# Clearing layer 2's accumulators on GpSimd instead of VectorE, and 30 unread products ahead of the gates instead of 27

## The diff under test

The three memsets of VectorE go. GpSimd clears both accumulators before the gathers of the third half block, after the results that were gathered into acc[1] have been mixed, and clears acc[0] again when block 0 has been stored. VectorE still waits for the count of cleared accumulators. Apart from that, 30 unread products run ahead of the gates instead of 27.

```diff
--- before.py
+++ after.py
@@ -508,6 +508,10 @@
             pool.wait_ge(rt_dest, 1)
             pool.wait_ge(layer1_out, 1)
             for hb in range(2 * BLOCKS):
+                if hb == 2:
+                    pool.wait_ge(x2_ready, 4)
+                    for n in range(2):
+                        pool.memset(acc[n][:, :, :], 0.0).then_inc(acc_zero, 1)
                 for tt in range(2):
                     if hb >= 2:
                         pool.wait_ge(x2_ready, (2 * (hb - 1) if hb > 2 else 0) + tt + 1)
@@ -521,6 +525,9 @@
                     pool.wait_ge(y_added, BT * E2 * (done + 1) + ADD_CREDIT)
                     for tt in range(BT):
                         pool.dma_start(out_tile(BT * done + tt), acc[done % 2][:, tt, :]).then_inc(stored, 16)
+                    if done + 2 < BLOCKS:
+                        pool.wait_ge(stored, 16 * BT * (done + 1))
+                        pool.memset(acc[done % 2][:, :, :], 0.0).then_inc(acc_zero, 1)
 
 
         @block.scalar
@@ -1005,11 +1012,6 @@
                 mix_half(hb, 2 * hb, hb, reused=False)
                 prep(1, hb, 0, hb * HALF)
             for b in range(BLOCKS):
-                if b >= 2:
-                    dve.wait_ge(stored, 16 * (b - 1) * BT)
-                else:
-                    dve.wait_ge(layer1_out, 1)
-                dve.memset(acc[b % 2][:, :, :], 0.0).then_inc(acc_zero, 1)
                 dve.wait_ge(acc_zero, b + 1)
 
                 def pair2(j, final):
@@ -1056,7 +1058,7 @@
 
             last_decays = psD[:, 2 * S - 512:2 * S]
             pe.wait_ge(warm_ready, 1)
-            unread(27, last_decays, warm[:, 0:P], warm[:, :])
+            unread(30, last_decays, warm[:, 0:P], warm[:, :])
             pe.wait_ge(sel_ready, 2)
             pe.wait_ge(signs_built, 3)
             pe.wait_ge(decay_ready, 1)
```

## The program it belongs to

```python
def reference(**kw):
    attn_out = _attn_ref(...)                 # (2, 8, 768, 40): gated state, one step per position
    x = attn_out.transpose(0, 2, 1, 3).reshape(1536, 320)
    x = _moe_ref(x=x, ...)                    # top 2 of 8 experts, relu(x @ w1) @ w2
    return _moe2_ref(x=x, ...)

def _moe2_ref(x, domain_probs, w1, w2):       # x (1536, 320), w1 (4, 320, 1024), w2 (4, 1024, 320)
    p = domain_probs / (domain_probs.sum(-1, keepdims=True) + 1e-09)
    out = np.zeros((N, D), dtype=np.float32)
    for e in range(E):
        h = np.maximum(x @ w1[e], 0.0)
        out += p[:, e:e + 1] * (h @ w2[e])
    return out
```

## The kernel as it stood

| | |
|---|---|
| times of three runs | 714.41, 716.03, 718.59 us |
| profiled execution, its span | 717.36 us, 715.5 us |
| TensorE busy | 681.7 us (95%) |
| VectorE, ScalarE, GpSimd busy | 387.2, 285.2, 99.6 us |
| chain of waits | TensorE 89%, VectorE 5% |
| clearing of acc on VectorE | 3 times, 1.125 us each, at 358.5, 477.7 and 596.9 us |
| GpSimd's memset of 128x1280 in layer 1 | 1.18 us |
| first product with the values | starts at 18.91 us |

### Profiler output for the unedited kernel

The page is one execution under the profiler, slowest core; times in us unless marked ns, Lnnn a source line. Parts: engine busy times, 40 slices in busy tenths (PEclk is TensorE's granted clock), DMA queues, the critical chain, the costliest instruction groups (busy, mean ns, idle before and its releaser), DMA issues.

```text
span 715.5 us, 11453 instructions
## 1 busy us (share of the span) xinstructions
PE 681.7 (95%) x4262; PEld 624.4 (87%) x4262; DVE 387.2 (54%) x637; ACT 285.2 (40%) x486; POOL 99.6 (14%) x141
## 2 busy tenths in 40 slices
PE   8999999999999999996399999999999999999997
PEld 7888986999999999996388998888898898888886
DVE  6577765666544754652355545555445645454422
ACT  6444624555443544551133433424324343242311
POOL 7343202522022020000602002010100001000000
PEclk8999999999999999999599999999999999999999
DMA  6345551755544658711563524234233252332001
GB/s 224 104 121 166 196 190 38 231 157 159 162 145 126 199 161 316 248 37 39 165 196 110 139 78 146 89 112 149 90 121 89 72 158 89 114 95 67 0 0 37
DMA packets 28665, 91.85 MB, mean 128 GB/s; under 512 B 4656, under 2 KB 10800, under 8 KB 28624
## 3 DMA queue, kind: packets, MB, share of 16 engines
q1 hardware_dynamic: 21328, 75.57, 34.8%
q0 software_dynamic: 3072, 10.49, 5.1%
q10 hardware_dynamic: 4224, 5.24, 2.0%
HBM read 76.87 MB, written 14.42 MB: 128 GB/s over the span
## 4 chain that ended last, share of the span: by engine, by line
PE 89%; DVE 5%; issue 2%; DMA 2%; ACT 1%; POOL 1%; DVEq 0%; SPq 0%; ACTq 0%; POOLq 0%
PE pY L1268 13%; PE pY L1270 12%; PE pY L1269 12%; PE pH L1253 9%; PE pH L1254 9%; PE pH L1255 9%; PE pH L1260 4%; PE pH L1258 4%; PE psYa L1140 3%; PE psS L1075 2%; PE pH L1204 1%; PE pT L1230 1%; PE psYa L1160 1%; PE psL L1183 1%; PE psD L1094 1%
## 5 line engine op out<-in xcount | busy, mean ns | idle before, releaser
L619 ACT ACTIVATE h_hi<-pH 128x512 fp32r<-128x512 f32 x160 | 95.6, 598 | 276.1 <-PE pH L1260 272.0
L940 DVE SCALAR_TENSOR_TENSOR h_lo<-pH,h_hi 128x512 fp32r<-128x512 f32 x160 | 110.4, 691 | 162.4 <-ACT h_hi L619 157.2
L1268 PE MATMUL pY<-w_hi,h_hi 128*128 128x320 f32 x608 | 189.2, 311 | 4.0 <-DVE h_lo L940 3.5
L1269 PE MATMUL pY<-w_lo,h_hi 128*128 128x320 f32 x608 | 187.5, 308 | 0.0
L1270 PE MATMUL pY<-w_hi,h_lo 128*128 128x320 f32 x608 | 187.5, 308 | 0.0
L1253 PE MATMUL pH<-x_hi,w_hi 128*128 128x512 f32 (+3 forms) x324 | 123.8, 382 | 3.5 <-issue 2.1
L1268 PEld LDWEIGHTS pY<-w_hi,h_hi 128*128 128x128 f32 x608 | 114.1, 188 | 12.8 <-issue 7.5
L739 DVE TENSOR_TENSOR w_lo<-stage,w_hi 128x1024 fp32r<-128x1024 f32 (+1 forms) x80 | 108.5, 1358 | 27.9 <-ACT w_hi L546 27.7
L1254 PE MATMUL pH<-x_lo,w_hi 128*128 128x512 f32 (+3 forms) x324 | 121.0, 373 | 0.0
L1255 PE MATMUL pH<-x_hi,w_lo 128*128 128x512 f32 (+3 forms) x324 | 120.5, 372 | 0.0
L1269 PEld LDWEIGHTS pY<-w_lo,h_hi 128*128 128x128 f32 x608 | 114.1, 188 | 3.3
(11 more groups left out here) (215 smaller groups left out, 642.8 us busy)
## 6 DMA issues: line engine op xcount, KB each, us to landing
stage<-in_w SPq DMA_DIRECT2D x40, 640.0 KB, 4.0
stage<-in_w SPq DMA_DIRECT2D x40, 512.0 KB, 3.5
stage<-in_w SPq DMA_DIRECT2D x40, 256.0 KB, 3.8
results_by_slot<-acc ACTq DMA_DIRECT2D x8, 640.0 KB, 3.4
results_by_slot<-X SPq DMA_DIRECT2D x8, 640.0 KB, 8.2
qk<-in_qk_t SPq DMA_DIRECT2D x16, 240.0 KB
kv<-in_kv_n SPq DMA_DIRECT2D x8, 480.0 KB
og<-in_o_n SPq DMA_DIRECT2D x2, 960.0 KB, 6.5
```

What stands on the lines that cost most here:

```text
L619: act.activation(HH[s % 2][:, :], pH[s % 2][:, :], ACT.Relu).then_inc(hh_done[layer], 1)
L940: dve.scalar_tensor_tensor(out=HL[s % 2][:, :], in0=pH[s % 2][:, :], scalar=0.0, in1=f32(HH[s % 2][:, :]), op0=ALU.max, op1=ALU.subtract). ...
L1268: pe.matmul(y[:, 0:XD], hh, wh, start=(f == 0), stop=False)
L1269: pe.matmul(y[:, 0:XD], hh, wl, start=False, stop=False)
```

## A guess before measuring

TensorE is busy 95% of the span, so the change was taken to pay only where TensorE stands still or runs slowly. 716.0 - 1.6 - 2.8 = 711.6, with 712.0 us taken as likeliest, range 710.2 to 715.4.

## Measured

About level: a run takes 0.2% less time than it did.

The changed kernel took 714.77 us (median of 19 runs, 712.02 to 717.3) against 716.03 us before (19 runs, 714.41 to 718.59). The ratio is 0.998 with a 95% interval of 0.9971 to 0.9989: faster by 0.2%, a third of what was forecast. The profiled execution has a span of 712.9 us against 715.5. That of the kernel before took 717.36 us, 1.3 us above its median, so the two traces differ by 2.6 us where the medians differ by 1.3.

The account below looks back on a forecast made before the run.

Parts of the forecast that it names:

- 1.6 us from the clearing: Layer 2, starts of blocks 1 and 2: without VectorE's memset TensorE's wait for h_lo goes, about 1.6 us at both together.
- 2.8 us from the clock at the start: Start, from 11.86 us to the first values product: a kept clock takes about 2.8 us off 7.05 us.
- VectorE's memset lay on the path at blocks 1 and 2 of layer 2 and not at block 0: Layer 2: the 1.12 us memset delays h_lo at blocks 1 and 2; at block 0 h_hi ends later, nothing won.
- GpSimd's memsets cost nothing: GpSimd's memset, 1.18 us in layer 1, runs where GpSimd idles; gathers it delays are read over 15 us later.
- The three products end near 10.1 us and delay nothing: Start: three more products at about 0.23 us each end near 10.1 us, before the gates at 10.26.
- The early fall of the clock, at about 11.4 us, was typical: Start: clock falls to 0.50 at about 11.5 us until 18.1; some of three earlier runs may not have had it.
- its way to 720 us: GpSimd's memset at 354 us slows VectorE's splits, the clock's fall moves into a longer stretch: 720 us; slower 0.04.

## Review

### Why the forecast was right on the clearing and wrong on the clock

The kernel was forecast at 712.0 us, 4 us or 0.6% faster than before, as the sum of 1.6 us from the clearing and up to 2.8 us from the clock at the start. It came out at 714.77, 1.3 us or 0.2% faster. **The cause of the measured gain is the clearing of the accumulators on GpSimd; the three unread products and the clock at the start brought nothing that can be measured at the end, and by the medians took part of the gain back.** The step of the forecast that failed is the second term: that three more products delay nothing, and that the 2.8 us of a kept clock reach the end. The clearing alone, with the products left at 27, gave 713.81 us (ratio to the kernel before 0.9959, interval 0.9943 to 0.9975). The products alone, with the clearing left on VectorE, gave 717.04 us against 716.35 (1.0008, 0.9995 to 1.002). Both together are at 0.998 (0.9971 to 0.9989), which just overlaps with the clearing alone.

**VectorE's memset lay on the path at blocks 1 and 2 of layer 2 and not at block 0: right.** At blocks 1 and 2 ScalarE's h_hi was ready before the memset ended, h_lo came late and TensorE waited. Without the memset TensorE has no such wait in either place. At block 0 nothing was won: there h_lo waited for h_hi in both kernels.

**1.6 us for the two: too small.** The same instructions of both traces show 1.2 us at block 1 and 1.0 at block 2, 2.2 in all; the kernel with the clearing alone shows 1.2 and 1.0. The term was read from the idle time of 0.78 us that the profile prints ahead of TensorE's product at block 2. But a product is printed as 0.40 us long while the next one starts 0.23 us after it, so its printed end hides part of the wait. From start to start the gap was 1.37 us at block 1 (478.64 to 480.01) where 0.23 is normal: 1.1 us lost. Block 1 was also taken to be like block 2, and it was the larger of the two (0.98 us of printed idle time in a trace of the kernel with 30 products and the clearing on VectorE).

**GpSimd's memsets cost nothing: right.** They took 2.27 us for two and 1.17 us for one. The first pair was done at 355.96 us, ahead of VectorE's first h_lo of layer 2 at 359.89, and the third at 482.72 us, over 110 us before block 2. GpSimd was not idle at the first place in the kernel before: there its next four gathers ran from 350.65 us. They now wait for VectorE and for the clears and start at 356.12, but VectorE reads what they bring only at 378.66. VectorE's two x_lo splits beside the first pair took 0.85 us in both traces, so they were not slowed. The Trainium skill (SBUF — State Buffer, section "Who interferes with whom") says that a VectorE instruction with at most one SBUF input, outside the 2-port modes, does not contend with GpSimd; a split reads PSUM and one SBUF tile, and the 0.85 us agree.

**The three products end near 10.1 us and delay nothing: wrong in three of four traces.** That took 0.23 us for each product from the end of one profile. In four traces with 30 products they ended at 10.04, 10.70, 11.23 and 11.43 us, and with 27 at 9.38 and 9.91, while the gates' inputs are ready at 10.1 to 10.2 us in all of them. How soon the products, which are slower at first, reach 0.23 us each differs from execution to execution. In the changed kernel's trace they pushed the gates back by 1.1 us. With 36 products instead of 27 and nothing else changed, the gates came at 12.40 us and the kernel took 718.0 us (1.0027, 1.0011 to 1.0042). The Trainium skill (TensorE: Matmul & The Clock Gate, section "What's actually happening") says that the monitor behind the gate runs freely and does not start over with the kernel, so that the point of the rise varies between runs, by about 500 ns either way. That it varies agrees with these ends, but they alone are 1.39 us apart, which is more than that figure.

**The early fall of the clock, at about 11.4 us, was typical: wrong.** It was read from a single execution. With the same 27 products, the trace of the kernel with the clearing alone had the fall more than a microsecond later and its values started at 17.38 us instead of 18.91. Half of the 2.8 us was already there without any added product. The other runs of the kernel before point the same way: of the 41 timed beside the experiments, ten had a mean granted clock of 0.980 or 0.981, as the profiled one had (0.980), and took 717.28 us or more, as it did (717.36); the other 31 had 0.983 to 0.987 and took 716.54 us or less.

**A kept clock takes 2.8 us off the start: right; that this reaches the end: wrong.** With the three products alone VectorE was 2.75 us ahead of the kernel before at 97.7 us, and 0.20 us behind it at 114.3. In between stands the routing, which assigns tokens to experts: TensorE runs 16 unread products, waits for VectorE, computes the tokens' ranks, runs 22 more unread products, and then inverts the assignment. In six of the seven traces on record the clock was full up to the 16; in five of them nothing else had been put ahead of the ranks. There TensorE stood 2.53 to 2.54 us, whether the 16 had begun at 94.3 or at 96.5 us, and in four of the five the clock fell. The 22 products then took 6.9 to 7.7 us instead of 5.3, on the chain. In the kernel before's trace the clock had fallen earlier, from about 97 us on, under the 16: they filled the wait (0.9 us idle) and the 22 ran at full clock. By these traces the lead was lost because the fall came behind the wait and not ahead of it, and not because the attention ended early; why it came ahead of it in that one trace no run shows. In the changed kernel's own trace a lead of 1.65 us at 98.8 us was 0.03 at 114.1. The forecast had named a fall that merely moves into a longer stretch as its way to 720 us; this is such a move, and it took 1.6 us. (Two small slips in its working: the ratio of 1.61 to 2.93 takes 3.2 us off 7.05, not 3.1, and the clock was low until 18.2 us, not 18.1.)

Filling the idle time with ten more products kept the clock at 1.00 and the 22 at 5.27 us in its trace. That fits, but as the same idle time was once followed by no fall, one trace does not prove it. The median stayed at 714.82 us all the same, and the trace has a new stop of 2.29 us whose cause is open. Running 11 instead of 22 let the inversion start 1.7 us earlier and gave 712.73 us (0.9955, 0.9939 to 0.9972); in its trace the clock stayed up in the routing, so only part of that, 0.9 us from the ranks to the inversion, is shown to come from the fewer products.

What stays open: how much the three products cost. By themselves they added 0.7 us to the median, and the changed kernel's median is 1.0 us above that of the clearing alone, but that they cost nothing is excluded only for nine added products.

### What to carry to other kernels

When a clear or another chore stands ahead of the first instruction of a block on an engine that TensorE waits for, give it to an engine that is idle well before; read its price from start to start of TensorE's products, not from the printed idle time. Before counting on a clock that is kept up by unread products, look at more than one execution for where it rises and falls, and follow the gain along the chain: unread products further on can stand on the chain too, and a fall that a wait hides in one execution can come behind the wait in another. The products that keep the clock up should end before the work they wait for, also in a run where the clock rises late.

### What the runs showed of the hardware

- Ahead of the first recorded change the column of the granted clock reads 1.00 although the products run slowly. From 5 to 6 us the window of the kernel before is

```profile
5.00:6.00 1.00, 1.00 (x6) 1.00 1.02 426
```

and that of the changed kernel is

```profile
5.00:6.00 1.00, 1.00 (x4) 1.00 0.97 388
```

with six and four products in one microsecond at the same printed clock. At the start, the count of products tells more than the column. (The figures are the window, its length and TensorE's busy time, the number of products, the granted clock, the DMA share and GB/s.)
- An idle time of 2.5 us of TensorE at the same place, behind the same 16 products, was followed by a fall of the clock in four traces and by none in a fifth.
- GpSimd's memset of 128x1280 float32 took 1.17 us and VectorE's 1.12: for clearing, GpSimd is hardly slower.
